# Recurrent state of an mLSTM layer in three blocks of three heads instead of four pairs

**Profile.** How to read it: one execution, slowest core, us unless ns; L and a number is a source line. 1 busy time by engine, 2 the same in 40 slices (tenths; PEclk the granted TensorE clock), 3 DMA queues, 4 the chain that set the end, 5 groups by cost and what they waited for, 6 DMA issues and landing times.

```text
span 367.0 us, 6131 instructions
## 1 busy us (share of the span) xinstructions
PE 358.5 (98%) x2339; PEld 347.4 (95%) x2339; DVE 194.4 (53%) x423; ACT 152.4 (42%) x323; POOL 129.2 (35%) x128
## 2 busy tenths in 40 slices
PE   8899999999999999999999999999999999999996
PEld 3788898999999999999999999999999999999996
DVE  7878764555343352144951686447934784431321
ACT  4678798889573232011341244505305302320310
POOL 6248878988988000010035300734414100000000
PEclk9999999999999999999999999999999999999999
DMA  7968999862434000003032100614051101001001
GB/s 155 249 178 227 239 297 280 208 192 55 147 99 138 20 0 0 20 28 121 1 109 71 56 0 8 226 54 162 2 161 38 36 2 54 0 20 36 1 18 38
DMA packets 18753, 34.36 MB, mean 94 GB/s; under 512 B 2637, under 2 KB 7893, under 8 KB 18725
## 3 DMA queue, kind: packets, MB, share of 16 engines
q1 hardware_dynamic: 17652, 32.40, 31.4%
q0 software_dynamic: 352, 1.31, 1.3%
q10 hardware_dynamic: 720, 0.27, 0.3%
HBM read 29.35 MB, written 4.62 MB: 93 GB/s over the span
## 4 chain that ended last, share of the span: by engine, by line
PE 90%; DVE 4%; ACT 3%; issue 2%; DMA 1%; ACTq 0%; DVEq 0%
PE ps L722 32%; PE ps L699 25%; PE ps L582 5%; PE ps L702 4%; PE ps L701 4%; PE ps L658 3%; PE ps L831 3%; PE ps L636 3%; PE ps L558 2%; PE ps L675 2%; PE ps L567 2%; PE ps L592 2%; PE ps L807 1%; PE ps L538 1%; PE ps L555 1%
## 5 line engine op out<-in xcount | busy, mean ns | idle before, releaser
L1015 ACT ACTIVATE h_hi<-ps 128x384 fp32r<-128x384 f32 x88 | 43.2, 491 | 117.9 <-PE ps L702 117.8
L1262 DVE SCALAR_TENSOR_TENSOR h_lo<-ps,h_hi 128x384 fp32r<-128x384 f32 x88 | 48.8, 555 | 54.5 <-ACT h_hi L1015 54.1
L1268 DVE TENSOR_TENSOR xt<-ps,xt 128x320 f32<-128x320 f32 x24 | 11.8, 490 | 65.6 <-PE ps L722 65.6
L722 PE MATMUL ps<-ch_hi,h_hi 128*128 128x320 f32 x144 | 45.1, 313 | 0.0
L722 PE MATMUL ps<-ch_hi,h_lo 128*128 128x320 f32 x144 | 44.5, 309 | 0.0
L722 PE MATMUL ps<-ch_lo,h_hi 128*128 128x320 f32 x144 | 44.5, 309 | 0.0
L722 PE MATMUL ps<-m_hi,h_hi 128*128 128x320 f32 x120 | 37.3, 311 | 0.0
L722 PE MATMUL ps<-m_hi,h_lo 128*128 128x320 f32 x120 | 37.1, 309 | 0.0
L722 PE MATMUL ps<-m_lo,h_hi 128*128 128x320 f32 x120 | 37.1, 309 | 0.0
L699 PE MATMUL ps<-uT_hi,ch_hi 128*128 128x384 f32 x96 | 32.5, 338 | 0.3 <-DVE xt L1444 0.3
L699 PE MATMUL ps<-uT_lo,ch_hi 128*128 128x384 f32 x96 | 32.1, 335 | 0.0
(11 more groups left out here) (165 smaller groups left out, 867.8 us busy)
## 6 DMA issues: line engine op xcount, KB each, us to landing
ch_raw<-in_ch SPq DMA_DIRECT2D x11, 384.0 KB, 6.2
vk<-in_vk SPq DMA_DIRECT2D x12, 328.0 KB, 4.9
raw<-in_kq SPq DMA_DIRECT2D x16, 240.0 KB, 3.6
m_raw<-in_m SPq DMA_DIRECT2D x11, 320.0 KB, 4.5
kq<-in_kq SPq DMA_DIRECT2D x16, 192.0 KB, 5.5
og<-in_o SPq DMA_DIRECT2D x12, 160.0 KB, 5.2
x_scratch<-xt SPq DMA_DIRECT2D x12, 160.0 KB, 2.2
out<-xt SPq DMA_DIRECT2D x12, 160.0 KB, 1.8
```

The lines of the kernel that those rows point to most:

```text
L722: mm = pe.matmul(bank, h[hx][:, f, i * P:(i + 1) * P], w[wx][:, f], start=(f == 0 and hx == 0 and wx == 0), stop=(f == FCH[k] - 1 and hx = ...
L1015: act.activation(h[0][:, f], h_bank(k, f), ACT.Relu).then_inc(hhi_done, 1)
L1262: dve.scalar_tensor_tensor(out=h[1][:, f], in0=h_bank(k, f), scalar=0.0, in1=f32(h[0][:, f]), op0=ALU.max, op1=ALU.subtract).then_inc(hlo_ ...
L1268: dve.tensor_tensor(xt[:, tile], o_bank(n), xt[:, tile], ALU.add).then_inc(o_done, 1)
```

**Old kernel.**

| | before |
|---|---|
| time, median of 3 (lowest to highest) | 368.78 us (368.74 to 370.17) |
| the profiled execution's own time, and its span | 368.92 us, 367.0 us |
| PE busy (matmul) | 358.5 us, 98% |
| PEld busy (weight load, overlaps PE) | 347.4 us, 95% |
| DVE busy | 194.4 us, 53% |
| ACT busy | 152.4 us, 42% |
| POOL busy | 129.2 us, 35% |
| chain that ended last, by engine | PE 90%, DVE 4%, ACT 3%, issue 2%, DMA 1% |

**Reference program.**

```python
for t in range(S):                                   # S = 768, B = 2, H = 8, D = 40
    m_new = np.maximum(f_gate[:, :, t] + m, i_gate[:, :, t])
    f_stab, i_stab = np.exp(f_gate[:, :, t] + m - m_new), np.exp(i_gate[:, :, t] - m_new)
    m = m_new
    C = f_stab[:, :, None, None] * C + i_stab[:, :, None, None] * np.einsum('bhd,bhe->bhde', vt, kt)
    n = f_stab[:, :, None] * n + i_stab[:, :, None] * kt
    h_tilde = np.einsum('bhde,bhe->bhd', C, qt)
    nq = np.einsum('bhd,bhd->bh', n, qt)[:, :, None]
    y[:, :, t] = sigmoid(o_gate[:, :, t]) * h_tilde / np.maximum(np.abs(nq), 1.0)
x = _moe_ref(x=heads_side_by_side(y), ...)           # (relu(x^T W1) W2)^T added, then relu(u W3) W4 added
return _moe2_ref(x=x, ...)                           # real part of a 2D FFT added, layer norm, relu(u W5) W6 added
```

**Change tried.** The eight heads lie in three blocks of three, three and two heads, at rows 0, 40 and 80 of 120. A state read or write is three matmuls instead of four, with up to 126 moving columns instead of 84. What a write gives between different heads of a block is set to zero by a multiplication with a mask (own) on VectorE, and for all chunks but the first of a batch the product is then added to C in a second operation. The part of the PSUM bank that the third, smaller block leaves unwritten is cleared once. The decays are selected straight from the gate rows (AB, 128 columns per matmul) instead of from the rows spread per head. The clearing of kw, C and qs on GpSimd goes away, and qs is loaded by one DMA from a layout prepared for it.

```diff
-PR = 64 + D
+TRI = 3
+NBK = 3
+SR = TRI * D
+BLOCKS = [(SR, TRI * DV), (SR, TRI * DV), (2 * D, 2 * DV)]
+ROWS_OF = [(0, 3), (3, 3), (6, 2)]
...
-    qs = at("qs", o + 12288, [P, 2, BP, CH])
-    eAb = at("eAb", o + 16384, [P, 2, BP, CH])
+    qs = at("qs", o + 12288, [P, 2, NBK, CH])
+    eAb = at("eAb", o + 15360, [P, 2, NBK, CH])
+    fresh = at("fresh", o + 18432, [P, NBK, TRI * DV])
...
-    kw = [at("kw0", o + 27008, [P, H, 64]), at("kw1", R_S + 3328, [P, H, 64])]
-    C = at("C", o + 29056, [P, BP, 2 * DV])
+    kw = [at("kw0", o + 27008, [P, H, D]), at("kw1", R_S + 4160, [P, H, D])]
+    C = at("C", o + 28288, [P, NBK, TRI * DV])
+    own = at("own", o + 29824, [P, TRI * DV])
...
-                if cc <= 2:
-                    sp.wait_ge(zero_ready, 4)
-                else:
+                if cc > 2:
                     sp.wait_ge(inter_done, inter_count(cc - 2))
                     if b == 1:
                         sp.wait_ge(c_scaled, scaled_count(cc - 2))
-                for r in range(2):
-                    half = slice(64 * r, 64 * r + D)
-                    sp.dma_start(qs[64 * r:64 * r + (DP, D)[r], t], a["kq"][r, 0:(DP, D)[r], c, 1, BP * b:BP * b + BP]).then_inc(ld_qs[t], 16)
-                    if b == 0:
-                        continue
-                    decay = ea_d[c, BP * r:BP * r + BP].rearrange("p t -> (p t)").partition_broadcast(D)
-                    sp.dma_start(eAb[half, t].rearrange("p a t -> p (a t)"), decay).then_inc(ld_qs[t], 16)
+                sp.dma_start(qs[0:SR, t].rearrange("p a t -> p (a t)"), a["q3"][:, b, c]).then_inc(ld_qs[t], 16)
+                for i in range(TRI if b == 1 else 0):
+                    first, count = ROWS_OF[i]
+                    decay = ea_d[c, first:first + count].rearrange("p t -> (p t)").partition_broadcast(D)
+                    sp.dma_start(eAb[D * i:D * i + D, t, 0:count].rearrange("p a t -> p (a t)"),
+                                 decay).then_inc(ld_qs[t], 16)
...
-                pe.wait_ge(c_done, 2 * inter_count(cc))
-                for p in range(BP):
-                    mm = pe.matmul(y_bank(cc)[:, p * 2 * DV:(p + 1) * 2 * DV], qs[0:PR, cc % 2, p], C[0:PR, p],
-                                   start=False, stop=False, skip_group_check=True)
+                pe.wait_ge(c_done, inter_count(cc))
+                for n, (rows, cols) in enumerate(BLOCKS):
+                    mm = pe.matmul(y_bank(cc)[:, n * TRI * DV:n * TRI * DV + cols], qs[0:rows, cc % 2, n],
+                                   C[0:rows, n, 0:cols], start=False, stop=False, skip_group_check=True)
                 mm.then_inc(inter_done, 1)
...
-                    pe.wait_ge(c_done, 2 * inter_count(cc))
-                for p in range(BP):
-                    mm = pe.matmul(S_BANK[0:PR, p * 2 * DV:(p + 1) * 2 * DV],
-                                   kw[cc % 2][:, 2 * p:2 * p + 2].rearrange("p h d -> p (h d)")[:, 0:PR],
-                                   vs[:, cc % 2, 2 * p:2 * p + 2].rearrange("p h d -> p (h d)"),
+                    pe.wait_ge(c_done, inter_count(cc))
+                else:
+                    pe.wait_ge(state_zero, 1)
+                for n, (rows, cols) in enumerate(BLOCKS):
+                    heads = slice(TRI * n, TRI * n + rows // D)
+                    mm = pe.matmul(S_BANK[0:rows, n * TRI * DV:n * TRI * DV + cols],
+                                   kw[cc % 2][:, heads].rearrange("p h d -> p (h d)"),
+                                   vs[:, cc % 2, heads].rearrange("p h d -> p (h d)"),
                                    start=True, stop=True)
                 mm.then_inc(state_done, 1)
...
-                for g in range(2):
-                    for r in range(2):
-                        mm = pe.matmul(EA_BANK[:, 2 * g * CH:2 * (g + 1) * CH], sel[:, g], R[:, t, r:4:2],
-                                       start=(r == 0), stop=(r == 1))
+                for n in range(NBK):
+                    mm = pe.matmul(EA_BANK[0:SR, n * CH:(n + 1) * CH], sel[0:GR, n], AB[0][0:GR, chunk_cols(cc)],
+                                   start=True, stop=True)
                 mm.then_inc(decay_done, 1)
...
-                act.activation(eAb[0:PR, t].rearrange("p a t -> p (a t)"), EA_BANK[0:PR, :],
+                act.activation(eAb[0:SR, t].rearrange("p a t -> p (a t)"), EA_BANK[0:SR, 0:NBK * CH],
                                ACT.Exp).then_inc(ea_done, 1)
...
+            dve.wait_ge(warm_done, WARM_UP)
+            dve.memset(S_BANK[:, 2 * TRI * DV:3 * TRI * DV], 0.0).then_inc(state_zero, 1)
...
+                blocks = own[0:SR, :].unsqueeze(1).to_broadcast([SR, NBK, TRI * DV])
+                new = S_BANK[0:SR, 0:NBK * TRI * DV].rearrange("p (q d) -> p q d", d=TRI * DV)
                 if c == 0:
-                    dve.wait_ge(zero_ready, 4)
+                    dve.wait_ge(ld_own, 16)
+                    dve.tensor_tensor(C[0:SR], new, blocks, ALU.mult).then_inc(c_done, 1)
                 else:
+                    dve.tensor_tensor(fresh[0:SR], new, blocks, ALU.mult).then_inc(fresh_done, 1)
+                    dve.wait_ge(fresh_done, scaled_count(cc))
                     dve.wait_ge(c_scaled, scaled_count(cc))
-                for r in range(2):
-                    rows_ = slice(64 * r, 64 * r + D)
-                    dst = C[rows_, :, r * DV:(r + 1) * DV]
-                    new = S_BANK[rows_, 0:H * DV].rearrange("p (q d) -> p q d", d=2 * DV)[
-                        :, :, r * DV:(r + 1) * DV]
-                    if c == 0:
-                        dve.tensor_copy(dst, new).then_inc(c_done, 1)
-                    else:
-                        dve.tensor_tensor(dst, new, dst, ALU.add).then_inc(c_done, 1)
+                    dve.tensor_tensor(C[0:SR], fresh[0:SR], C[0:SR], ALU.add).then_inc(c_done, 1)
...
-            for t in range(2):
-                pool.memset(kw[t][:, :, :].rearrange("p a t -> p (a t)"), 0.0).then_inc(zero_ready, 1)
-            pool.memset(C[:, :, :].rearrange("p a t -> p (a t)"), 0.0).then_inc(zero_ready, 1)
-            pool.memset(qs[:, :, :, :].rearrange("p s a t -> p (s a t)"), 0.0).then_inc(zero_ready, 1)
-            pool.wait_ge(zero_ready, 4)
...
-                pool.tensor_tensor(qs[0:PR, t], qs[0:PR, t], eAb[0:PR, t], ALU.mult).then_inc(qs_done, 1)
+                pool.tensor_tensor(qs[0:SR, t], qs[0:SR, t], eAb[0:SR, t], ALU.mult).then_inc(qs_done, 1)
...
-                decay = eAb[0:PR, cc % 2, :, CH - 1:CH].to_broadcast([PR, BP, 2 * DV])
-                pool.tensor_tensor(C[0:PR], C[0:PR], decay, ALU.mult).then_inc(c_scaled, 1)
+                decay = eAb[0:SR, cc % 2, :, CH - 1:CH].to_broadcast([SR, NBK, TRI * DV])
+                pool.tensor_tensor(C[0:SR], C[0:SR], decay, ALU.mult).then_inc(c_scaled, 1)
...
-    sel = np.zeros((P, 2, P), np.float32)
+    sel = np.zeros((GR, NBK, SR), np.float32)
     for first in (0, 32):
-        for n in range(H):
-            sel[first + n, n % BP // 2, 64 * (n // BP):64 * (n // BP) + 64] = 1.0
+        for n, head in enumerate(rho):
+            sel[first + n, head // TRI, D * (head % TRI):D * (head % TRI) + D] = 1.0
+    heads = np.pad(q, ((0, 0), (0, 1), (0, 0), (0, 0))).reshape(B, NBK, TRI, NC, CH, D)
...
+        "q3": heads.transpose(2, 5, 0, 3, 1, 4).reshape(SR, B, NC, NBK * CH),
+        "own": np.kron(np.eye(TRI, dtype=np.float32), np.ones((D, DV), np.float32)),
```

More of the change, by code:

```diff
@@ L201, in build @@
            for j, n in enumerate(("hi", "lo"))] for b in range(B)]
-    sel = at("sel", R_S + 1280, [P, 2, P], F32R)
-    sel_raw = at("sel_raw", R_S + 2304, [P, 2, P])
+    sel = at("sel", R_S + 1280, [P, NBK, SR], F32R)
+    sel_raw = at("sel_raw", R_S + 2720, [P, NBK, SR])
     mask_raw = at("mask_raw", R_S + 6144, [P, P])
@@ L266, in build @@
         sem("gate_step"), sem("reset_ready"), sem("ea_ready"), sem("ah_done"), sem("ab_hi"))
-    const_ready, mask_done, rl_ready, zero_ready, ab_zero = (
-        sem("const_ready"), sem("mask_done"), sem("rl_ready"), sem("zero_ready"), sem("ab_zero"))
+    const_ready, mask_done, rl_ready, ab_zero = (
+        sem("const_ready"), sem("mask_done"), sem("rl_ready"), sem("ab_zero"))
     clear = [sem("clear0"), sem("clear1")]
@@ L277, in build @@
     decay_done, ea_done, sel_ready = sem("decay_done"), sem("ea_done"), sem("sel_ready")
+    ld_own, fresh_done, state_zero = sem("ld_own"), sem("fresh_done"), sem("state_zero")
     whi_done, wlo_done = sem("whi_done"), sem("wlo_done")
@@ L345, in qs_count @@
     def qs_count(cc):
-        return sum((32, 64)[e // NC] for e in range(cc + 1) if e % NC and e % 2 == cc % 2)
+        return sum((16, 64)[e // NC] for e in range(cc + 1) if e % NC and e % 2 == cc % 2)
     def piece(n):
@@ L611, in decays @@
             def decays(cc):
-                t = cc % 2
                 if cc == 1:
@@ L648, in mix_back @@
                     if b == 1 and tile == 0:
-                        pe.wait_ge(c_done, 4 * (NC - 1))
```

(14 more changed lines are left out.)

**After the run.** New time over old: 1.016, so slower.

The kernel after takes 375.19 us (median of 4, 374.52 to 375.76) against 369.05 us for the kernel before (median of 4, 368.74 to 370.17; the 368.78 us above is the median of the first three): ratio 1.016, 95% interval 1.0139 to 1.018. It is 6.1 us slower, where 366.3 us had been forecast.

A forecast was written before the change was run, and what follows sets the result against it. The prediction took TensorE, busy 98% of the span, as the bound. From 368.8 us it took 1.95 (second batch) and 1.4 (first), added 0.7 (VectorE, PSUM clearing): 366.1, stated as 366.3 us, range 364.8 to 368.7.

The forecast's parts named there:

- A read and a write of the state: On TensorE, one of four multiplies fewer: read 0.86 to 0.64 us, write 0.73 to 0.56 us.
- a decay selection: On TensorE, four matmuls in 0.53 us become three of 128 columns in 0.32 us: 0.2 us less, five times.
- Widening the moving side: In TensorE's state reads and writes, 126 moving columns nearly free, as stationary columns seem to pace passes, 0.84 to 0.88 ns apiece.
- the forecast pace: TensorE passes: 107 ns in reads and decay selections; in writes four of 105 and two of 70 ns.
- 1.95 us gained in the second batch: All five state reads and five writes stand on the chain there: 5 x 0.39 = 1.95 us gained.
- 1.4 us in the first: First batch: TensorE sheds 1.95 + 1.0 us, but VectorE and ScalarE hold the chain about half: 1.4 us gained.
- the forecast's sum: Whole kernel: 368.8 - 1.95 - 1.4 + 0.7 = 366.1 us, stated as 366.3.
- Mask and addition: VectorE's state update: two operations of 0.55 us, 1.1 us instead of 0.66, 0.45 us more in eight updates.
- 0.7 us in all lands on the path: One longer VectorE update on the chain plus 0.2 us for clearing the PSUM bank: 0.7 us lost.
- The way to slower: All eight longer VectorE updates delay scores and finish, TensorE's savings become waits: 372.6 us; chance of slower 0.09.
- GpSimd's work shrinks: GpSimd, like ScalarE, gets slightly less work, off the path; no size given.

**Why the forecast of a gain was wrong.**

The forecast was 366.3 us; the kernel took 375.19. The main cause is one VectorE instruction: the addition of the masked part to the state has two SBUF inputs, where the kernel before added from PSUM, and once, behind a GpSimd instruction on only 40 partitions, it took 7.97 us instead of 0.55. TensorE stood still for 4.85 us and then ran 6.1 us at the lower clock (1.2 instead of 2.4 GHz), about 7.9 us in all. Two runs show it from both sides: with the mask multiplied in PSUM, so that the addition reads PSUM and SBUF, the kernel took 367.81 us; with both inputs left in SBUF and only a wait of GpSimd for the completion of its 40-partition instruction added, it took 367.57 us.

Point by point:

- *A read and a write of the state lose one of four matmuls and fall to 0.64 and 0.56 us; a decay selection falls from 0.53 to 0.32.* Right in kind. Measured: 0.63 and 0.61 us, and 0.46 us for the selection. Widening the moving side was nearly free, as forecast: with 126 columns the read's passes begin 109 to 112 ns apart at 70.9 us, against 107 ns with 84. The write and the selection were sized too low, by 0.05 us (ten times) and 0.14 us (five times). Their later passes come at the forecast pace (107 to 112 ns in the write at 72.4 us, and 71 ns in its smaller block; 105 ns in the selection at 22.0 us), but the second pass begins only 139 and 157 ns behind the first, and the log weights 196 ns behind the selection's last. With the decay selection alone taken from the gate rows, in four matmuls of 128 columns, the kernel before did not change (369.2 us, ratio 1.0005).
- *1.95 us gained in the second batch and 1.4 us in the first.* Too high. The kernel after began the log weights at 48 us 0.8 us ahead, but by 55.5 us it had lost this lead (the mixer's matmuls begin at 55.46 us against 55.26): ScalarE waited 1.6 us for the output gates, which landed at 51.5 us as they had at 51.3. Moving this load ahead, on top of the mask in PSUM, took away the wait (0.2 us left) but gave no time that can be told from noise (366.84 and 367.61 us against 367.81), so where the first batch's gain goes is open. Once the long wait is gone the whole change is worth 1.7 us (mask in PSUM, ratio 0.9955) or 1.3 us (GpSimd's wait, 0.9964), with intervals from 0.7 to 2.5 us, and not the 2.65 us of the forecast's sum.
- *Mask and addition take 0.55 us each, 0.45 us more per update, of which 0.7 us in all lands on the path.* This is the step that failed: the cost of the addition. The size of the two operations was right to 0.01 us for the mask and for the addition where nothing holds it up. But the addition was costed by its number of elements, from rows whose instructions read PSUM (0.50 us for 320 elements, 0.69 for 512), and these say nothing on what it shares with GpSimd. The eight additions took 13.4 us instead of 4.4, 7.97 us of it in one. With the mask left out for all chunks but the first of a batch the kernel took 367.06 us against 367.81 with the mask in PSUM, which noise does not separate, so even the 0.7 us charged for the work itself is not shown. The profile of the kernel before had rows that warn of the true cost. Its Fourier mixer runs the same VectorE instruction, with two SBUF inputs, once while GpSimd is idle (0.89 us for two) and once during GpSimd's splits (2.57 us for two):

```profile
178.86 0.89 DVE L1326 TENSOR_TENSOR xt<-fold,sums 128x320 f32<-128x320 f32 x2
255.55 2.57 DVE L1326 TENSOR_TENSOR xt<-fold,sums 128x320 f32<-128x320 f32 x2
254.43 3.34 POOL L1541 TENSOR_TENSOR m_lo<-m_raw,m_hi 128x640 fp32r<-128x640 f32 x2 [1.21 <-ACT m_hi L880]
```

- *The way to slower: all eight longer updates hold up scores and finish, 372.6 us.* Right in direction and engine, wrong in mechanism: seven of the eight additions took 0.55 to 1.26 us, and the eighth did the harm. The profile of the kernel before showed where it would happen: GpSimd busy 9.9 of the 10 us between 90 and 100 us, behind a 40-partition instruction, and an update of the state at 89.9 us. No row of it showed that such an instruction makes the wait last the whole row.
- *GpSimd's work shrinks, off the path.* Its busy time fell from 129.2 to 126.9 us, and yet GpSimd set the time, through VectorE's wait for it, not through its results.

The kernel before itself shows how much that input matters. With its additions fed through a copy in SBUF it took 390.7 us, with the copy in PSUM 370.97 us.

**What to carry to other kernels.**

Before an operation on VectorE gets a second SBUF input, look at what GpSimd does at that time; if it is busy, keep one input in PSUM (a mask can be multiplied there in place) even if that saves no work. Where that can't be done, and an instruction of GpSimd on part of the partitions (40, 64 and 112 were tried) stands ahead of a row of instructions that need not wait for each other, let GpSimd wait for its completion before the row: one such wait was worth 7.6 us here (375.19 against 367.57 us). In a profile, compare VectorE instructions of one form with two SBUF inputs by how long they last while GpSimd works and while it rests. And when you price a stall of TensorE, add what follows it: behind 4.85 us without a matmul the clock took about another 3 us.

**What the runs showed of the hardware that was not expected.**

- In a small kernel made for it, a VectorE addition with two SBUF inputs waits for the GpSimd instruction that is running: it takes 2.13 us behind 768 elements, 3.75 behind 1536, and 0.55 with one input in PSUM. More instructions in the row, 24 instead of 6, don't lengthen it (1.19 us for both at 320 elements). In the kernel itself, clears of one column between the splits didn't shorten the long wait (8.07 us).
- If an instruction on 40, 64 or 112 partitions stands ahead of the row and the row does not wait for it, the addition waits for the whole row (11.7 us for six instructions), whichever partitions the addition itself uses. The likely reading is that GpSimd's parts stay shifted against one another by the 1.26 us of that short instruction, so that there is no moment at which all of them are between two instructions; what is shown is the wait, not the shift. In the kernel the addition got in near 97.3 us, about where GpSimd's last weighting of keys (kw, 97.39 us) begins. The instruction behind that one waits for its completion, so the parts that were ahead would have stood still then; this was not tested by itself.
- A wait of GpSimd on a count that is already reached does not help (addition 7.96 us, kernel 374.21 us); a real wait for completion does (0.55 us, 367.57 us).
